# New order of all engines in each slot of fused attention and two gated layers, another PSUM bank for the last keys' transposes, and weight splits moved to GpSimd

**Trace summary.** One profiled execution on the slowest core, in us unless ns is written; L12 is line 12 of the kernel. 1 busy time (PEld: TensorE's weight loads), 2 busy tenths in 40 slices (PEclk: granted clock), 3 DMA queues, 4 the chain that ended last, 5 costly groups with the idle time before them and its releaser, 6 DMA issues.

```text
span 1286.6 us, 18516 instructions
## 1 busy us (share of the span) xinstructions
PE 1168.3 (91%) x6866; PEld 991.6 (77%) x6866; DVE 564.3 (44%) x1136; ACT 545.6 (42%) x1055; POOL 428.4 (33%) x449
## 2 busy tenths in 40 slices
PE   5886777789999799998999999999999999999999
PEld 3445667667777677776777788899999999999998
DVE  6885666555555555555555423331121212112111
ACT  5775666545545555545455533531222212122212
POOL 2113555644544445444454323211111111111111
PEclk8998999999999999999999999999999999999999
DMA  9796665433333333333333042320000001000000
GB/s 226 206 314 192 184 175 165 124 99 94 104 93 96 119 93 108 94 98 116 96 104 94 21 149 92 105 87 3 26 25 25 25 1 41 9 25 1 26 1 25
DMA packets 71865, 118.26 MB, mean 92 GB/s; under 512 B 19552, under 2 KB 34912, under 8 KB 70624
## 3 DMA queue, kind: packets, MB, share of 16 engines
q1 hardware_dynamic: 71776, 117.08, 31.5%
HBM read 96.99 MB, written 20.05 MB: 91 GB/s over the span
## 4 chain that ended last, share of the span: by engine, by line
PE 56%; DVE 13%; issue 13%; ACT 11%; POOL 4%; DMA 1%; DVEq 1%; SPq 0%; POOLq 0%; ACTq 0%
PE ps_s L1524 12%; PE ps_y L1537 12%; DVE prob L1004 6%; PE ps_h L1524 6%; PE ps_pt L1524 6%; ACT prob L691 5%; PE ps_y L1406 5%; PE ps_h L1384 5%; DVE wbuf L1029 3%; PE ps_s L1313 2%; PE ps_pt L1384 2%; PE ps_pt L1343 2%; DVE small L1012 1%; ACT wbuf L709 1%; PE ps_pt L1335 1%
## 5 line engine op out<-in xcount | busy, mean ns | idle before, releaser
L1406 PE MATMUL ps_y<-fr,wbuf 128*128 128x512 f32 (+1 forms) x960 | 227.3, 373 | 1.0 <-POOL fr L605 1.0
L1384 PE MATMUL ps_h<-fr,wbuf 128*128 128x512 f32 (+1 forms) x864 | 212.9, 378 | 2.1 <-DVE g_all L1041 1.8
L652 POOL TENSOR_TENSOR fr<-gate_all,fr 128x384 fp32r<-128x384 f32 x72 | 72.8, 1011 | 379.0 <-ACT fr L917 379.0
L1406 PEld LDWEIGHTS ps_y<-fr,wbuf 128*128 128x128 f32 x960 | 167.2, 190 | 28.6 <-POOL fr L605 1.9
L600 POOL TENSOR_SCALAR prob<-prob,small 128x576 f32<-128x576 f32 x144 | 110.6, 779 | 205.5 <-DVE small L1014 205.5
L691 ACT ACTIVATE prob<-prob,small 128x576 f32<-128x576 f32 x144 | 111.8, 776 | 143.0 <-DVE small L1004 143.0
L1384 PEld LDWEIGHTS ps_h<-fr,wbuf 128*128 128x128 f32 x864 | 146.2, 191 | 23.7 <-DVE g_all L1041 2.9
L1537 PE MATMUL ps_y<-wbuf,fr 128*128 128x512 f32 x648 | 161.1, 393 | 0.0
L1524 PE MATMUL ps_s<-fr,wbuf 128*128 128x384 f32 x864 | 156.4, 335 | 0.0
L1524 PEld LDWEIGHTS ps_s<-fr,wbuf 128*128 128x128 f32 x864 | 151.6, 188 | 3.0
L605 POOL TENSOR_TENSOR fr<-g_all,fr 128x512 fp32r<-128x512 f32 (+1 forms) x80 | 111.1, 1388 | 98.4 <-ACT fr L725 98.0
(11 more groups left out here) (119 smaller groups left out, 1529.1 us busy)
## 6 DMA issues: line engine op xcount, KB each, us to landing
biasb<-bias_scratch SPq DMA_DIRECT2D x272, 144.0 KB, 2.9
bias_scratch<-bias_ev SPq DMA_DIRECT2D x36, 288.0 KB, 4.8
raw<-k_t SPq DMA_DIRECT2D x32, 288.0 KB, 3.0
pool<-w_chunks SPq DMA_DIRECT2D x12, 768.0 KB, 4.3
raw<-q_t SPq DMA_DIRECT2D x32, 256.0 KB, 2.9
w_land<-w_chunks SPq DMA_DIRECT2D x16, 512.0 KB, 5.8
rest_v<-v_p SPq DMA_DIRECT2D x8, 640.0 KB, 6.8
rest_k<-k_t SPq DMA_DIRECT2D x16, 288.0 KB, 5.4
```

What stands on the lines that cost most here:

```text
L1384: mm = eng.matmul(hidden_bank(u, c)[:, w], ww[:, cols], x[:, d, w], start=d == 0 and i == 0, stop=d == KC - 1 and i == 2)
L1406: mm = eng.matmul(y_bank(u, d), ww[:, cols], g[c % 2][:, w], start=c == 0 and i == 0 and (u > 0 or d % 2 == 0), stop=c == C1 - 1 and i == ...
```

**Starting point.**

- time, median of 3: 1287.23 us (1287.11 to 1289.7)
- profiled execution: 1288.36 us, span 1286.6 us
- TensorE matmul busy: 1168.3 us (91%)
- TensorE weight load busy: 991.6 us (77%)
- VectorE / ScalarE / GpSimd busy: 564.3 / 545.6 / 428.4 us (44 / 42 / 33%)
- mean granted TensorE clock: 0.987

**Computes.**

```python
# q, k, v: (4, 8, 576, 64); attention with a bias from a small MLP on relative positions
scores = scale * np.matmul(q, k.transpose(0, 1, 3, 2))
x = (psi_rel / psi_i)[..., None]
bias = np.maximum(x @ w1 + b1, 0.0) @ w2          # hidden 32, one value per head
attn = softmax(scores + bias.transpose(2, 0, 1)[None])
x = np.matmul(attn, v)                            # -> (2304, 512)
h = x @ w_in;  g = h - np.tanh(h);  x = g @ w_out             # 512 -> 2048 -> 512
g = x @ w_gate;  out = (silu(g) * (x @ w_val)) @ w_out2       # 512 -> 1536 -> 512
```

**Change tried.**

- Ten bias rounds run before the rest tiles instead of eight, and the 26 others are spread over 19 steps. The three added steps hold score tiles 0 to 2 of the first head, whose tile 3 is made in the first slot. The last bias block is stored in two parts, and the first head's bias, keys, queries and values are loaded earlier.
- In unit 0's slots GpSimd makes both the high and the low part of every odd weight tile (`w1_split`). Before, ScalarE made all the high parts, and GpSimd the low part of the last two of each four.
- For heads other than the first of a unit, in units 2 to 4 of the numbering of `Head`, the transposes of the last keys go to bank `ps_h` instead of `ps_pt`, and wait for VectorE's read of a hidden chunk (`v_g`) instead of its read of a transposed tile (`v_pt`).
- The order of each engine's work in a slot is new, for the first slot, the others of unit 0, the first of a later unit and the rest. In those of later units `tanh` and the gating of the second hidden chunk come last (but for the last slot of a unit), and all the transposed tiles but the last come before the first score tile.

The core of the diff:

```diff
--- before.py
+++ after.py
@@ -78,8 +78,9 @@
 
 NQUAD = RT * GQ
 BLOCKS = [RT - 1] + list(range(RT - 1))
-BEFORE = 8
-STEP_ROUNDS = [2] * 14 + [0] * 2
+BEFORE = 10
+LEAD = 3
+STEP_ROUNDS = [2] * 7 + [1] * (9 + LEAD)
 
 
...
         def w1_on_pool(k):
-            return k >= W1_FIRST and k % W1_PART >= 2
+            return k >= W1_FIRST and k % 2 == 1
+
+        def w1_at_scalar(k):
+
+            return sum(not w1_on_pool(i) for i in range(k + 1))
...
         def end_bank(hd):
-            return ps_y[:, 3, :] if hd.unit == 1 else ps_pt
+
+            return ps_y[:, 3, :] if hd.unit == 1 else ps_pt if hd.h == 0 else ps_h
 
...
             def store_bias(i):
-                eng.wait_ge(a_bias, GQ * (i + 1))
-                for gg in range(4):
-                    dst = bias_d[BLOCKS[i], :, :, :].rearrange("(m g) q n -> g m (q n)", g=4)[gg, :, :]
-                    eng.dma_start(dst, bias_ev[i % EV][32 * gg:32 * gg + 32, :, :].rearrange("p q n -> p (q n)"))\
-                       .then_inc(d_bias_out[i % EV], 16)
+                parts = 2 if i == RT - 1 else 1
+                n = GQ // parts
+                for part in range(parts):
+                    qs = slice(part * n, (part + 1) * n)
+                    eng.wait_ge(a_bias, GQ * i + (part + 1) * n)
+                    for gg in range(4):
+                        dst = bias_d[BLOCKS[i], :, qs, :].rearrange("(m g) q n -> g m (q n)", g=4)[gg, :, :]
+                        eng.dma_start(dst, bias_ev[i % EV][32 * gg:32 * gg + 32, qs, :].rearrange("p q n -> p (q n)"))\
+                           .then_inc(d_bias_out[i % EV], 16)
 
...
             rows_stored(1)
             for i in range(BR):
                 load_bias(i)
             load_k(0)
             load_q(0)
-            store_bias(1)
-            done = 2
+            done = 1
+            while GQ * (done + 1) <= BEFORE:
+                store_bias(done)
+                done += 1
             w1_early = iter(range(4))
-            for k in range(RTILES):
-                h = k // 2
-                while done < RT and GQ * (done + 1) <= step_first[k + 1]:
...
+            first_bias = H
+            for k in range(RTILES + LEAD):
+                h, stored_before = k // 2, done
                 if k % 2:
                     if h + 2 < H:
                         load_rest_k(h + 2)
                     if h + BR < H:
                         load_bias(h + BR)
-                    if h >= 1 and h + 1 < H:
-                        load_rest_v(h + 1)
-                if k >= 6 and k % 2 == 0:
+                elif h >= 2 and h < H:
+                    load_rest_v(h)
+                while done < RT and GQ * (done + 1) <= step_first[k + 1]:
+                    store_bias(done)
+                    done += 1
+                if (k >= last_tile_with(first_bias - BR) + 1 and first_bias < H + LEAD
...
                         load_w1(c)
-            for i in range(H, H + BR):
+            for i in range(first_bias, H + NT):
                 rows_stored(1 + 2 * (i - H + 1))
                 load_bias(i)
-            load_k(1)
-            load_q(1)
-            rows_stored(RT)
-            for t in range(NT):
...
+                eng.wait_ge(p_w1hi, sum(w1_on_pool(i) for i in range(k + 1)))
                 eng.tensor_tensor(lo, w1_from(k), hi.bitcast(F32), ALU.subtract).then_inc(p_w1lo, 1)
+
+            def w1_split(k):
+                eng.wait_ge(d_w1[k // 2], 16)
+                hold(eng)
+                eng.tensor_scalar(w1_at(k)[0], w1_from(k), 1.0, 1.0, ALU.mult, ALU.mult).then_inc(p_w1hi, 1)
+                w1_low(k)
 
...
+                    norm(tile_of(q, 3))
+                    return
                 split_v(v)
+                if u == 0:
+                    for k in tiles[0:1]:
+                        w1_split(k)
+                    split_g(u, c)
+                    for k in tiles[1:2]:
+                        w1_split(k)
+                    norm(tile_of(q, 0))
+                    norm(tile_of(q, 1))
+                    split_k(p)
+                    split_g(u, c + 1)
+                    norm(tile_of(q, 2))
+                    norm(tile_of(q, 3))
+                    return
                 split_g(u, c)
                 if q is not None:
                     norm(tile_of(q, 0))
                     norm(tile_of(q, 1))
-                for k in tiles[0:1]:
-                    w1_low(k)
-                if p is not None:
-                    split_k(p)
-                split_g(u, c + 1)
-                for k in tiles[1:]:
-                    w1_low(k)
+                if c == C1 - 2:
+                    split_g(u, c + 1)
                 if q is not None:
                     norm(tile_of(q, 2))
                     norm(tile_of(q, 3))
+                if c < C1 - 2:
+                    split_g(u, c + 1)
+                if p is not None:
+                    split_k(p)
 
             scale_rest_q()
-            for k in range(RTILES - 2):
+            for k in range(RTILES + LEAD):
                 norm(k)
-            split_k(HEADS[0])
-            norm(RTILES - 2)
-            norm(RTILES - 1)
-            norm(tile_of(HEADS[0], 0))
-            norm(tile_of(HEADS[0], 1))
-            split_k(HEADS[1])
-            norm(tile_of(HEADS[0], 2))
-            norm(tile_of(HEADS[0], 3))
+                if k == 8:
+                    split_k(HEADS[0])
+                if k == 10:
+                    split_v(HEADS[0])
             slots(slot)
...
+                if u == 0:
+                    tanh(u, c)
+                    pt_high(v, 1)
+                    g_high(u, c)
                     pt_high_end(v, 0)
-                    next_exp(0)
-                    tanh(u, c)
-                    pt_high(v, 2)
-                    g_high(u, c)
-                    next_exp(1)
-                    y_out(u - 1, [0, 1])
-                    pt_high(v, 3)
-                    y_out(u - 1, [2, 3])
-                else:
-                    tanh(u, c)
-                    pt_high_end(v, 0)
-                    g_high(u, c)
                     next_exp(0)
                     pt_high(v, 2)
                     next_exp(1)
                     pt_high(v, 3)
+                    pt_high_end(v, 1)
+                    next_exp(2)
+                    tanh(u, c + 1)
+                    for k in tiles[0:1]:
+                        w1_high(k)
+                    if last:
+                        x_high(u + 1)
+                    next_exp(3)
+                    g_high(u, c + 1)
+                    q_high(p)
+                    o_part(v)
+                    for k in tiles[1:2]:
+                        w1_high(k)
+                    return
+                pt_high(v, 1)
+                tanh(u, c)
+                if begins:
...
+                    pt_high(v, 3)
+                    next_exp(0)
                 pt_high_end(v, 1)
-                tanh(u, c + 1)
+                next_exp(1)
+                if last:
+                    tanh(u, c + 1)
+                    x_high(u + 1)
+                    g_high(u, c + 1)
+                    next_exp(2)
+                    o_part(v)
+                    if p is not None:
+                        q_high(p)
+                    next_exp(3)
+                    return
                 next_exp(2)
-                if last and u < PARTS - 1:
-                    x_high(u + 1)
-                g_high(u, c + 1)
                 o_part(v)
                 if p is not None:
                     q_high(p)
                 next_exp(3)
+                tanh(u, c + 1)
+                g_high(u, c + 1)
 
             eng.wait_ge(dve_tab, 5)
...
+                    q_low(p)
+                    return
+                if u == 0:
+                    gated(u, c)
+                    next_score(0)
+                    pt_low(v, 1)
+                    pt_low_end(v, 0)
+                    next_score(1)
+                    pt_low(v, 2)
+                    next_score(2)
                     pt_low(v, 3)
                     pt_low_end(v, 1)
-                    next_score(2)
+                    next_inverse(0)
+                    next_score(3)
+                    gated(u, c + 1)
                     for k in tiles[0:1]:
                         w1_low(k)
-                    next_score(3)
-                    gated(u, c + 1)
...
+                        q_low(q)
+                        inverse(tile_of(v, 2), 2)
+                pt_low(v, 1)
+                gated(u, c)
                 pt_low(v, 2)
+                pt_low_end(v, 0)
+                next_score(0)
+                pt_low(v, 3)
                 next_score(1)
+                pt_low_end(v, 1)
                 next_inverse(0)
-                pt_low(v, 3)
-                pt_low_end(v, 1)
-                gated(u, c + 1)
-                next_score(2)
-                if last and u < PARTS - 1:
+                if last:
+                    gated(u, c + 1)
```

(186 more changed lines are left out.)

132 lines of the change are left out of this document (82 added, 50 removed).

**Forecast.** The prediction took the kernel, where the change acts, as bound by TensorE with gaps made by other engines' order. 13 us in unit 0's slots plus 9 in the later ones gave 22 us, so 1265 us, range 1249 to 1285.

**Effect.** Run time went down by 4.1%.

The changed kernel takes 1233.36 us (median, 1233.22 to 1239.92) against 1287.37 us: a ratio of 0.9586, 95% interval 0.9556 to 0.9615, or 54.0 us less.

The account below looks back on a forecast made before the run.

Parts of the forecast that it names:

- 13 us net: Unit 0's slots: 15 us for the weight parts and keys' split plus 6 for score tiles, 21 at most, less a new chain.
- a new chain: Unit 0's slots: a new chain over GpSimd takes back some of the 21 us at most, leaving 13.
- The 6 us for more layer work ahead of the score tiles: Unit 0's slots: score tiles' 11.9 us of waits for VectorE fall by half, as more layer work stands before them.
- stay or grow: Later slots: the transposed tiles follow one another closer, so their 15.1 us of waits stay or grow by some.
- arrived at 9 us: Slots of units 1 to 3: net gain counted, after perhaps 15 us from another bank for the last keys' transposes.
- The bank's term: Later slots: another bank takes perhaps 15 of the 19.4 us that the last keys' transposes wait for VectorE.
- counted as nothing: First stage: it gets three score tiles and two orders of loads, unit 0's slots lose them; no gain or loss counted.
- The way to the other side: Later slots' two waits only change places, and three steps stretch the first stage beyond unit 0's saving: about 1293 us; slower 0.12.

**Why the gain was more than twice what was predicted.**

**The main cause.** The kernel became 54.0 us faster, mostly because the slots of units 1 to 3 lost 33.4 of their 480.8 us (from the output of head 7 to that of head 31). There TensorE had waited 43.1 us for VectorE's reads of one PSUM bank, `ps_pt`. In each slot the four transposed tiles, two end groups (the transposes of the last keys) and the output go through that bank, and each waits until ScalarE has copied the one before and VectorE has read it for the low part. Of the 43.1 us, 19.4 stood before the second end group, 15.1 before the second tile and 8.6, in three slots, before a first tile behind an output. Two parts of the change took them away. With the end groups put back into `ps_pt` and all else as changed, the stage took 470.6 us instead of 447.4, a regular slot 19.2 us instead of 18.2, and the kernel 1257.5 us. So the new order of the engines alone is worth 10.2 of the 33.4 us, and the other bank, given that order, 23.2 us.

What the order took away is the second tile's wait. TensorE in the kernel before, from the end of one slot into the next (start us, us, instructions, then idle time ahead of them and its releaser):

```profile
462.62 2.22 PE L1406 MATMUL ps_y<-fr,wbuf 128*128 128x512 f32 x9
464.68 0.60 PE L1335 MATMUL ps_pt<-ident,prob 128*128 128x128 f32 x4
465.03 2.31 PE L1384 MATMUL ps_h<-fr,wbuf 128*128 128x512 f32 x9
468.18 0.63 PE L1335 MATMUL ps_pt<-ident,prob 128*128 128x128 f32 x4 [0.84 <-DVE wbuf L1029]
```

and VectorE at the same place:

```profile
463.61 0.69 DVE L1048 TENSOR_TENSOR xy_stage<-ps_pt,xy_stage 64x512 f32<-64x512 f32 x1 [2.07 <-ACT xy_stage L735]
464.34 0.76 DVE L1004 CUSTOM_DVE_ANT_0 prob<-ps_s,biasb 128x576 f32<-128x576 f32 x1
...
465.14 1.84 DVE L990 SCALAR_TENSOR_TENSOR fr<-raw,fr 64x512 fp32r<-64x512 f32 x1
...
467.36 0.67 DVE L1029 TENSOR_TENSOR wbuf<-ps_pt,wbuf 128x512 fp32r<-128x512 f32 x1
```

The first tile (464.68) is followed by layer work enough for 2.31 us. But VectorE has stood idle for ScalarE's copy of the output, then reads the last score tile and splits the queries, and comes to the first tile only at 467.36; its read ends at 468.03, and TensorE stops for 0.84 us. The new order lets VectorE read the last score tile ahead of the output, and gives TensorE 18 matmuls of layer work instead of nine before the first tile. Here is TensorE with that order, the end groups still in `ps_pt`:

```profile
471.78 2.94 PE L1468 MATMUL ps_h<-fr,wbuf 128*128 128x512 f32 x12
474.56 1.52 PE L1490 MATMUL ps_y<-fr,wbuf 128*128 128x512 f32 x6
475.93 0.60 PE L1419 MATMUL ps_pt<-ident,prob 128*128 128x128 f32 x4
476.28 2.32 PE L1468 MATMUL ps_h<-fr,wbuf 128*128 128x512 f32 x9
478.43 0.60 PE L1419 MATMUL ps_pt<-ident,prob 128*128 128x128 f32 x4
```

The second tile (478.43) has the same layer work ahead of it and no longer waits, in this slot or in any other; the 8.6 us behind an output fell to 1.1. Which of the two moves did it was not tried apart.

What the bank took away are the waits of the end groups and of the tile behind the first of them. In the new order with the end groups in `ps_pt` they were 8.0 us before end groups and 10.7 us before the fourth tile. The timeline of the changed kernel, with the end groups (L1430) in the hidden layer's bank:

```profile
457.82 0.63 PE L1419 MATMUL ps_pt<-ident,prob 128*128 128x128 f32 x4
458.20 1.63 PE L1493 MATMUL ps_y<-fr,wbuf 128*128 128x512 f32 x6
459.67 0.38 PE L1430 MATMUL ps_h<-ident,prob 128*128 128x128 f32 x2
459.81 0.78 PE L1397 MATMUL ps_s<-fr 128*128 128x288 f32 x4
460.43 0.60 PE L1419 MATMUL ps_pt<-ident,prob 128*128 128x128 f32 x4
```

Two uses of `ps_pt` (457.82 and 460.43) now have 2.6 us between them with an end group in another bank in the middle, and no line carries an idle time. Over the stage TensorE stood still 18.1 us less than with the end groups in `ps_pt`, and the same matmuls kept it busy for 5.1 us less (433.2 against 438.3). The bank is worth this only in the order made for it: the new bank with the old interleaving of tiles and scores took 493.3 us in this stage, more than before. The Trainium skill says of banks in "Perfetto Trace Analysis", section "Matmuls", that independent groups should rotate through different PSUM banks so that the evacuation of one overlaps the next. The traces agree (in the new order 10.7 + 8.0 + 0.4 us of waits for VectorE's reads of `ps_pt` fall to 1.7 + 0.5 us), and they add that the other bank has waits of its own (17.0 + 28.9 us with the old interleaving).

**Unit 0's slots: mechanism right, size near, one term wrong.** The prediction said that GpSimd stood behind a high weight part made late by ScalarE, with the next keys' split behind that, and counted 13 us net (15 for this, 6 for the score tiles, less a new chain). The stage gained 14.8 us. The weight split alone, put into the kernel before, made the stage 15.4 us shorter and the kernel 17.3 us faster; the changed kernel with the split put back lost 12.1 us in the stage and took 1251.6 us, with the wait for the keys' split back at 13.3 us. The 6 us for more layer work ahead of the score tiles didn't come as such: those waits for VectorE went from 11.9 to 0.2 us, but 7.9 us of new ones stand before transposed tiles behind an output, and with the split alone, where the score tiles waited 14.1 us, the stage was as short (107.2 against 107.8 us). Against other traces of the same slots on the same chip (105.1 and 103.9 us) the order is worth 3 us at most. In the changed kernel GpSimd is busy for 84.7 of these 107.8 us, and waits 15.3 us, from 130 to 245 us, for the load of the values. That it sets the pace there is argued from these two numbers and was not tried.

**The later slots: the failed step.** The prediction took 15 of the 19.4 us before the last keys' transposes, then let the 15.1 us of the transposed tiles "stay or grow", since the tiles would follow one another closer, and arrived at 9 us. The stage gained 33.4. The step that failed is that the tiles' wait stays: it charged the new order some 6 us, where the order alone gave 10.2. That wait stood before the second tile of a slot, behind work that VectorE had in its own order ahead of the read of the first, and it went with the new order in either bank (to 0.4 us with the end groups in `ps_pt`, to 0.5 us without). Part of the order's 10.2 us comes in the turn from one unit to the next: with the order alone the eight slots of a unit took 156.2 us where they had taken 161.8, and with the bank 149.4. The bank's term was right in kind and too small: 15 us counted, 23.2 measured, for in the new order the end groups in `ps_pt` also held the fourth tile, for 10.7 us.

**The first stage: counted as nothing, and left open.** The first output came 0.9 us earlier in the traces of the two kernels, with three score tiles more ahead of it. But the traced execution of the changed kernel was the long one, and on another chip three kernels with the new first stage came to this point at 128.8, 128.8 and 129.0 us (mean granted clock in the stage 0.91, 0.91 and 0.93) and one with the old stage at 134.2 us (0.91). So the new first stage may be worth some 5 us, and no run took it alone. Where the first head's tiles stand is not what gives them: with the tiles behind the bias rounds instead of among them the kernel took 1236.7 us against 1234.7 on the same chip, with overlapping intervals. The two additional bias rounds ahead of the rest tiles and the earlier loads were not tried.

**The stages add up**: 0.9 + 14.8 + 33.4 - 0.6 = 48.5 us, the difference of the spans. The other 5.5 us of the 54.0 are missing because the profiled execution of the changed kernel was longer than its median by 6.6 us, and that of the kernel before by 1.0. The mean granted clock of the changed kernel was 0.986 in that execution, against 0.993 and 0.994 in the other three. In its trace the clock was 0.89 up to 160 us and 1.00 behind that, so those microseconds lie, as far as the clock tells, in the first stage and the first slots of unit 0. The way to the other side, that the waits in the later slots only change places, did happen, but in the kernel with the new bank and the old interleaving, which took 1277.3 us.

**What to carry to other kernels.**

Give each wait on a bank its place in the period: which write waits, and what the engine that must read the bank has in its own order ahead of that read. A wait behind such other work goes when the order changes, though the bank is as crowded as before; a wait behind the copy and read of the last group goes when a group moves to another bank. So price a new order and a new bank each by the waits that it reaches. Before moving a turn into a bank that another chain uses, write down what each engine must have done by then: the move is worth its price only with an order that has other work there. Where an engine waits in order for a part that a second engine makes late, and work that others need stands behind it, let the waiting engine make that part itself, even at more busy time.

**What was unexpected of the hardware.**

The mean granted clock of TensorE from 80 to 130 us was 0.82 in the first trace of the changed kernel and 0.78 in the second, against 0.90 before, although it was busy about as long (34.8 and 34.5 of 50 us, 35.9 before). If only the levels of 1.2 and 2.4 GHz occur, 0.78 is 44% of the stretch at the lower one. In the 40 us before this the clock was 1.00 in all three. The new order is not clearly what does it: the kernel before with the weight split alone had 0.86 here, and so had the new bank with the old interleaving in the later slots, whose first stage is the changed kernel's. The stage's length didn't follow this clock either: the first output came at 131.9 us with 0.78, at 128.8 us with 0.83 and at 133.3 us with 0.90.
